# GpSimd rounds each head's queries, keys and values; ScalarE reads both halves of the value products

**Profiler page.** How to read it: one execution, slowest core, us unless ns; L and a number is a source line. 1 busy time by engine, 2 the same in 40 slices (tenths; PEclk the granted TensorE clock), 3 DMA queues, 4 the chain that set the end, 5 groups by cost and what they waited for, 6 DMA issues and landing times.

```text
span 808.9 us, 10771 instructions
## 1 busy us (share of the span) xinstructions
PE 775.9 (96%) x3744; PEld 652.2 (81%) x3744; DVE 360.2 (45%) x524; ACT 437.8 (54%) x795; POOL 396.3 (49%) x359
## 2 busy tenths in 40 slices
PE   3899999999999779999999999999999999999997
PEld 2798998998988667888888888888888888888886
DVE  2688888888887223224222422232222322222222
ACT  2588887887887234445444544454444444444443
POOL 3224675585475576445445444444444454454451
PEclk9999999999999989999999999999999999999999
DMA  6657768869760623332333333323333423343321
GB/s 168 145 123 173 178 155 191 177 145 205 187 174 13 162 77 92 92 103 84 100 100 89 99 97 87 103 89 94 105 95 88 157 92 91 105 143 92 104 66 52
DMA packets 50485, 94.86 MB, mean 117 GB/s; under 512 B 11136, under 2 KB 13184, under 8 KB 50432
## 3 DMA queue, kind: packets, MB, share of 16 engines
q1 hardware_dynamic: 50432, 94.18, 44.3%
HBM read 66.06 MB, written 3.24 MB: 86 GB/s over the span
## 4 chain that ended last, share of the span: by engine, by line
PE 88%; POOL 3%; issue 3%; DMA 2%; DVE 2%; ACT 1%; SPq 1%; ACTq 0%; POOLq 0%; DVEq 0%
PE ring L779 32%; PE ring L803 8%; PE trans L803 8%; PE ring L801 8%; PE trans L801 8%; PE out_acc L762 7%; PE trans L743 7%; PE ring L731 4%; PE ring L732 4%; PE out_acc L718 3%; DMA y_qk<-lo 1%; POOL lo L309 1%; DVE neg_max L605 1%; POOL wo_lo L373 1%; DMA w_raw<-in_w_in 0%
## 5 line engine op out<-in xcount | busy, mean ns | idle before, releaser
L373 POOL TENSOR_TENSOR wo_lo<-w_raw,wo_hi 128x512 fp32r<-128x512 f32 x96 | 124.7, 1299 | 268.1 <-ACT wo_hi L517 268.1
L779 PE MATMUL ring<-x_hi,wi_hi 128*128 128x512 f32 x384 | 153.4, 400 | 8.5 <-POOL wi_lo L368 8.5
L779 PE MATMUL ring<-x_hi,wi_lo 128*128 128x512 f32 x384 | 152.7, 398 | 0.0
L779 PE MATMUL ring<-x_lo,wi_hi 128*128 128x512 f32 x384 | 152.6, 397 | 0.0
L524 ACT ACTIVATE act_raw<-ring 128x512 f32<-128x512 f32 x96 | 57.6, 600 | 149.8 <-PE ring L779 149.8
L368 POOL TENSOR_TENSOR wi_lo<-w_raw,wi_hi 128x512 fp32r<-128x512 f32 x96 | 125.1, 1303 | 5.6 <-ACT wi_hi L511 5.6
L476 ACT ACTIVATE probs<-ring,neg_max 128x768 f32<-128x768 f32 x96 | 86.7, 903 | 48.9 <-DVE neg_max L605 46.7
L605 DVE TENSOR_REDUCE neg_max<-ring 128x1 f32<-128x768 f32 x96 | 91.2, 950 | 40.1 <-PE ring L732 40.1
L666 DVE SCALAR_TENSOR_TENSOR act_raw<-act_raw,s_col 128x512 f32<-128x512 f32 x48 | 41.0, 855 | 151.5 <-ACT act_raw L524 151.5
L669 DVE SCALAR_TENSOR_TENSOR act_raw<-act_raw,ring 128x512 f32<-128x512 f32 x48 | 33.1, 689 | 161.0 <-ACT act_raw L524 161.0
L615 DVE TENSOR_TENSOR pt_lo<-trans,pt_hi 128x512 fp32r<-128x512 f32 x144 | 93.7, 678 | 3.1 <-ACT pt_hi L484 3.0
(11 more groups left out here) (85 smaller groups left out, 1324.9 us busy)
## 6 DMA issues: line engine op xcount, KB each, us to landing
w_raw<-in_w_in SPq DMA_DIRECT2D x96, 256.0 KB, 2.8
w_raw<-in_w_out SPq DMA_DIRECT2D x96, 256.0 KB, 2.6
raw<-in_qk SPq DMA_DIRECT2D x16, 384.0 KB, 3.2
x_qk<-hi SPq DMA_DIRECT2D x32, 192.0 KB, 4.2
y_qk<-hi SPq DMA_DIRECT2D x32, 192.0 KB, 4.8
y_qk<-lo SPq DMA_DIRECT2D x32, 192.0 KB, 5.1
inv_rows<-inv_dram SPq DMA_DIRECT2D x16, 384.0 KB, 4.9
v_raw<-in_v SPq DMA_DIRECT2D x16, 192.0 KB, 4.0
```

The source lines that it names most:

```text
L373: g.tensor_tensor(wo_lo[u % 2][:], w_raw[:, (2 * u + 1) % RW], words(wo_hi[u % 2][:]), ALU.subtract).then_inc(wo_lo_done, 1)
L779: m = mm(hid[u % 2], a[u % 2][:, w], c[:, x], start=n == 0, stop=n == 3 * KT - 1)
```

**Old kernel.**

| | before |
|---|---|
| median of 3 runs (lowest to highest) | 812.74 us (812.48 to 812.9) |
| the profiled execution: its time, its span | 810.8 us, 808.9 us |
| TensorE busy | 775.9 us (96%) |
| VectorE busy | 360.2 us (45%) |
| ScalarE busy | 437.8 us (54%) |
| GpSimd busy | 396.3 us (49%) |

**Task.**

```python
# q, k, v: (2, 8, 768, 64); x: 1536 tokens of 512; hidden layers of 2048
mask = q_bucket[:, :, :, None] == k_bucket[:, :, None, :]    # 6 hash bits each: sign of q @ proj, k @ proj
scores = np.where(mask, scale * np.matmul(q, k.transpose(0, 1, 3, 2)), -1e9)
attn = np.exp(scores - scores.max(-1, keepdims=True))
attn = attn / (attn.sum(-1, keepdims=True) + 1e-09)
x = np.matmul(attn, v)                                       # heads side by side: 1536 x 512
h = x @ w_in;  r = np.maximum(h, 0.0);  x = (s * (r * r) + b) @ w_out
h = x @ w_in2; x = (h * np.clip(h + 3.0, 0.0, 6.0) / 6.0) @ w_out2
```

**Patch.** Rounding a head's queries and keys (`split_high`) and its values (`values_high`) moves from ScalarE to GpSimd, which already takes the remainders (`split_low`, `values_low`). In GpSimd's list `split_high` and `split_low` stand at step 3 instead of `split_low` at step 4. The second half of the value products is read by ScalarE at step 5 (`read_products(h - 1, 1)`) and no longer by VectorE; for the last head it comes after `wo_high(1)` in ScalarE's list.

```diff
@@ -301,12 +301,26 @@
                 g.tensor_scalar(raw[h % 2][:], raw[h % 2][:], q_scale[:], 1.0, ALU.mult, ALU.mult
                                 ).then_inc(scaled, 1)
 
+            def split_high(h):
+                pool.wait_ge(scaled, h + 1)
+                if h:
+                    pool.wait_ge(parts_placed[(h - 1) % 2], ((h - 1) // 2 + 1) * 96)
+                    pool.wait_ge(z_ready, 2 * h)
+                    pool.wait_ge(lo_done, h)
+                g.tensor_copy(hi[:], raw[h % 2][:]).then_inc(hi_done, 1)
+
             def split_low(h):
                 pool.wait_ge(hi_done, h + 1)
                 if h:
                     pool.wait_ge(parts_placed[(h - 1) % 2], ((h - 1) // 2 + 1) * 96)
                     pool.wait_ge(z_ready, 2 * h)
                 g.tensor_tensor(lo[:], raw[h % 2][:], words(hi[:]), ALU.subtract).then_inc(lo_done, 1)
+
+            def values_high(h):
+                pool.wait_ge(v_loaded[h % 2], h // 2 * 16 + 16)
+                if h >= 2:
+                    pool.wait_ge(pv_ready, 2 * h - 2)
+                g.tensor_copy(v_two[h % 2][:, :, own(h)], v_raw[h % 2][:]).then_inc(v_hi_done, 1)
 
             def values_low(h):
                 pool.wait_ge(v_hi_done, h + 1)
@@ -392,10 +406,12 @@
                             pattern=[[1, P]], channel_multiplier=-1).then_inc(consts_done, 1)
             pool.wait_ge(cols_done, 2)
             scale_queries(0)
+            split_high(0)
             split_low(0)
             g.memset(words(pt_hi[:, :, P:BW]), 1.0).then_inc(ones_done, 1)
             g.memset(words(pt_lo[:, :, P:BW]), 0.0).then_inc(ones_done, 1)
             scale_queries(1)
+            split_high(1)
             split_low(1)
             scale_queries(2)
             for i in range(NU):
@@ -412,9 +428,11 @@
                     inverses(h - 1)
                 if t == 2 and h % 2 == 0 and h >= 4:
                     add_mean(pair)
-                if t == 4 and h + 2 < NH:
+                if t == 3 and h + 2 < NH:
+                    split_high(h + 2)
                     split_low(h + 2)
                 if t == 5:
+                    values_high(h)
                     values_low(h)
                 if t == 5 and h % 2 == 0 and h >= 4:
                     x_low(pair)
@@ -460,14 +478,6 @@
         def _(act):
             sc = nc.scalar
 
-            def split_high(h):
-                act.wait_ge(scaled, h + 1)
-                if h:
-                    act.wait_ge(parts_placed[(h - 1) % 2], ((h - 1) // 2 + 1) * 96)
-                    act.wait_ge(z_ready, 2 * h)
-                    act.wait_ge(lo_done, h)
-                sc.activation(hi[:], raw[h % 2][:], ACT.Copy).then_inc(hi_done, 1)
-
             def exponential(u):
                 at = slice(u, u + 1)
                 act.wait_ge(max_done, u + 1)
@@ -483,20 +493,15 @@
                     act.wait_ge(pv_ready, 2 * (h - 1) + (1 if 4 * g + 3 < 18 else 2))
                 sc.activation(pt_hi[:, *blocks(n)], turned_at(n), ACT.Copy).then_inc(pt_hi_done, 1)
 
-            def values_high(h):
-                act.wait_ge(v_loaded[h % 2], h // 2 * 16 + 16)
-                if h >= 2:
-                    act.wait_ge(pv_ready, 2 * h - 2)
-                sc.activation(v_two[h % 2][:, :, own(h)], v_raw[h % 2][:], ACT.Copy).then_inc(v_hi_done, 1)
-
-            def read_first_half(h):
-                act.wait_ge(pv_ready, 2 * h + 1)
+            def read_products(h, c):
+                act.wait_ge(pv_ready, 2 * h + c + 1)
                 if h % 2 == 0 and h >= 4:
                     act.wait_ge(x_lo_done, h // 2 - 1)
                 if h % 2 and h >= 3:
                     act.wait_ge(rest_odd, (h // 2) * 16)
                     act.wait_ge(odd_moved, (h // 2) * 16)
-                sc.activation(home(h)[:, 0:OW // 2], out_acc[:, 0:OW // 2], ACT.Copy).then_inc(c0_read, 1)
+                sc.activation(home(h)[:, c * (OW // 2):(c + 1) * (OW // 2)], out_acc[:, 0:OW // 2], ACT.Copy
+                              ).then_inc((c0_read, c1_read)[c], 1)
 
             def x_high(pair):
                 act.wait_ge(whole_done, pair + 1)
@@ -548,21 +553,17 @@
                             act.wait_ge(stored, blk * KT * 16)
                         sc.activation(result[:, m], acc[m][:], ACT.Copy).then_inc(copied_act, 1)
 
-            split_high(0)
-            split_high(1)
             for i in range(NU + LAG):
                 h, t = divmod(i, QT)
                 if t == 3 and h:
-                    read_first_half(h - 1)
+                    read_products(h - 1, 0)
+                if t == 5 and h:
+                    read_products(h - 1, 1)
                 if i < NU:
                     exponential(i)
                 if i >= LAG:
                     for n in groups_of(i - LAG):
                         turned_high(n)
-                if t == (3 if h else 4) and h + 2 < NH:
-                    split_high(h + 2)
-                if t == 4:
-                    values_high(h)
                 if t == 4 and h % 2 == 0 and 4 <= h:
                     x_high((h - 4) // 2)
                 if i == NU - 7:
@@ -573,8 +574,9 @@
                     wi_high(1)
             act.wait_ge(sb_loaded, 32)
             hidden(0)
-            read_first_half(NH - 1)
+            read_products(NH - 1, 0)
             wo_high(1)
+            read_products(NH - 1, 1)
             for u in range(1, NUNIT):
                 if u + 1 < NUNIT:
                     wi_high(u + 1)
@@ -614,15 +616,6 @@
                 dve.wait_ge(pt_hi_done, n + 1)
                 vec.tensor_tensor(pt_lo[:, *blocks(n)], turned_at(n), words(pt_hi[:, *blocks(n)]), ALU.subtract
                                   ).then_inc(pt_lo_done, 1)
-
-            def read_second_half(h):
-                dve.wait_ge(pv_ready, 2 * h + 2)
-                if h % 2 == 0 and h >= 4:
-                    dve.wait_ge(x_lo_done, h // 2 - 1)
-                if h % 2 and h >= 3:
-                    dve.wait_ge(rest_odd, (h // 2) * 16)
-                    dve.wait_ge(odd_moved, (h // 2) * 16)
-                vec.tensor_copy(home(h)[:, OW // 2:OW], out_acc[:, 0:OW // 2]).then_inc(c1_read, 1)
 
             vec.memset(q_scale[0:HD], SCALE).then_inc(cols_done, 1)
             vec.memset(q_scale[HD:P], 1.0).then_inc(cols_done, 1)
@@ -647,8 +640,6 @@
                     hash_bits(h + 1, 0)
                 if t == 1 and h and h + 1 < NH:
                     hash_bits(h + 1, 1)
-                if t == 5 and h:
-                    read_second_half(h - 1)
                 if i < NU:
                     row_max(i)
                 if i > LAG:
@@ -697,8 +688,6 @@
 
             for u in range(NUNIT):
                 hidden(u)
-                if u == 0:
-                    read_second_half(NH - 1)
                 if u % NF == 0 and u:
                     read_acc(u // NF - 1)
             read_acc(2 * NBLK - 1)
```

**Forecast.** TensorE was taken to bound the attention, losing short waits for VectorE and GpSimd. 812.7 us less 3 (start) and 3 (steady heads), plus 0.5 (passage), gave about 807.2 us, between 803.5 and 811.0 us.

**Outcome.** Run time stayed within half a per cent, down by 0.27%.

| | before | after |
|---|---|---|
| median (lowest to highest), 6 runs each | 812.64 us (811.69 to 812.90) | 810.54 us (809.15 to 811.34) |
| ratio, 95% interval | | 0.9973 (0.9960 to 0.9986) |
| the profiled execution: its time, its span | 810.8 us, 808.9 us | 811.34 us, 809.6 us |

The change makes the kernel faster by 2.1 us; 5.4 us were forecast. The two profiled executions alone would say the opposite, 0.7 us more span: the one of before was faster than all six timed ones of its kernel, the one of after is the slowest of its six. So the traces are used for where time goes in a stretch, and the medians for the total.

The account below looks back on a forecast made before the run.

Parts of the forecast that it names:

- Its read of the bank may hold the hash products about 0.1 us: Steady heads: ScalarE's read of the second half may delay TensorE's hash products about 0.1 us, taken off the gain.
- the steady heads: Some 14 heads: 4 us gained by shorter waits for VectorE, 3 us net after the price of ScalarE's read.
- The 0.3 us per steady head from VectorE: Taking VectorE's 0.55 us read out before the head's boundary shortens TensorE's waits 0.3 us in some 14 heads: 4 us.
- The start: Head 2's remainder comes nearly 3 us earlier with GpSimd rounding; TensorE's 2.28 us idle vanishes: 3 us gained with the clock.
- The clock: At the start, perhaps 1 us of low clock after TensorE's pause vanishes too, within the 3 us gained.
- The passage to the networks: After the last head ScalarE's read delays rounding the third unit's weights; remainder, sum and DMA come later: 0.5 us lost.
- The end: After the passage, the networks were forecast not to change.
- The way to the other side: GpSimd's rounding takes 1.8 us, hash products wait longer every second head, passage loses 2 us: 814.5 us; slower, chance 0.08.

**Why the prediction was right in its direction and wrong in its size.**

The forecast was 807.2 us, 5.4 us faster; the measured median is 810.54 us, 2.1 us faster (812.64 us before, ratio 0.9973, 0.9960 to 0.9986). It lies inside the range of 803.5 to 811.0 us, but near its upper end, and the gain is well under half of what was forecast.

**The main cause.** The change is two moves, and they do not simply add up. Rounding queries, keys and values on GpSimd instead of ScalarE is what makes the kernel faster: with that move alone and the second half still read by VectorE it took 809.23 us, ratio 0.9958. The read on ScalarE at the place it was given does not add to this (both moves together: 810.54 us): ScalarE's list has the copy into `x_hi` (0.84 us) ahead of the read in even heads, TensorE's hash products need the bank that is being read, and in each of the heads 4, 6, 8, 10 and 12 they waited 0.69 us, which made these heads 15.38 us long instead of 14.7. With the read put ahead of that copy and nothing else altered, the waits were gone, all heads from head 3 on took 14.61 to 14.65 us and the kernel 806.29 us, ratio 0.9923. With the read alone moved to ScalarE, behind the values' rounding and the copy into `x_hi`, TensorE waited 0.36 us and 1.09 us in turn and the kernel took 818.38 us, ratio 1.0072. So the read's engine was not the fault, but what stood ahead of it there.

**"Its read of the bank may hold the hash products about 0.1 us" is the step that failed.** It gave every head the same 0.1 us, as if the read followed the rounding of the turned block at once. In the odd heads this was nearly so: the weight load waited 0.16 us. In the even heads the copy into `x_hi` stands between, and the price was 0.90 us at the weight load, 0.69 us at the matmul. The trace of before showed that copy at 150.02 us, right behind the values' rounding; taking the rounding away left it as the next thing ahead of the read. Five times 0.7 us are 3.5 us. With it, and with less from VectorE than was forecast, the steady heads turned from a gain of 3 us into a loss: from head 3 to head 15 the changed kernel took 179.47 us and the kernel before 176.65 us. That is 5.8 us beside the forecast in one term, more than the 3.3 us by which the total missed. So the total is nearer than its terms, and by luck: the forecast had nothing for the two places after the last head that made good part of it (below).

**The 0.3 us per steady head from VectorE** were too much as well. After the hash products TensorE reached the next value products 0.24 us sooner (4.50 us after the hash products' weight load instead of 4.74 us), but the read's 0.16 us went off again, and odd heads went from 14.70 to 14.65 us only. With the better order all heads took nearly the same 14.65 us. Over 14 heads that is about 0.7 us, where 4 us were forecast before the read's price, 3 us with it. In the delayed heads part of VectorE's time could not be used at all: before it made the hash bits it stood idle 0.77 us for the hash products.

**The start** had the right mechanism and twice its size: 3 us were forecast, and the hash products of head 2 ran 1.54 us earlier. The rounding on GpSimd cost what was expected (0.83 us; 0.91 had been taken), but it could not start before 27.10 us, when the DMA of head 1's low parts had landed, so 1.04 of the 2.28 us of waiting remained. The clock did not gain: it was 0.66 of full speed between 30 and 35 us in the trace of after, as in that of before, behind a pause of TensorE in both. And the first hash products of all came 0.35 us later (8.11 instead of 7.76 us), for a reason given in the last section.

**The passage to the networks** was forecast to lose 0.5 us. ScalarE did wait for the last read until 265.76 us and rounded the third unit's weights at 266.15 instead of 261.65 us. But the remainder of these weights then took 1.29 us instead of 1.73 us, and the sum behind it came no later than before: from GpSimd's inverses of the last head to the DMA behind the sum it was 10.21 us in the trace of after (260.28 to 270.49 us) and 10.25 us in that of before (259.54 to 269.79 us). This term was nought, and a little before it 0.55 us were gained: from head 15's hash products to the networks' first unit the kernel took 29.79 us instead of 30.34 us.

**The end** was forecast not to change. From the start of the last unit to the end of the span it took 13.13 us in the trace of before and 12.04 us in that of after, 1.1 us less, with the same instructions; the wait for the last stores was 1.8 us instead of 2.8 us. All three kernels in which ScalarE reads the second half show the 12.04 us, and all three traces in which VectorE does show 13.05 to 13.13 us. Why is open.

**The way to the other side** was a rounding as slow as the subtraction on GpSimd, 1.8 us. It took 0.83 us, and with the rounding alone moved every head stayed at 14.70 us; the engine's longer list never ended a wait that mattered.

**What stays open.** With the rounding alone moved the hash products of head 15 ran at 221.68 us, 2 us before those of the kernel before (223.57 and 223.71 us in two traces), out of a gain of 3.0 to 3.4 us. The changed kernel was 1.3 us behind there and yet is 2.1 us faster by the medians. The passage and the end give back 1.6 us of this; the rest falls between the networks' first and twelfth unit, which took 76.5 and 78.0 us in two traces of one and the same kernel and 77.5 us in that of after, and is not settled.

**What to carry to other kernels.**

When work is moved to an engine that has time, look at what stands directly ahead of it in that engine's list, in every variant of the loop body and not only in the one that was read: here a copy of 0.84 us in every second head. Something that frees a shared buffer belongs ahead of work that nobody is waiting for, and the price of a wrong order is a wait on the engine that bounds, times the repeats. A change made of two moves is best measured in both parts, and in both orders: the read's move alone cost 6.2 us, on top of the rounding's move about 1 us, and one step further up in the list it gained 2.9 us. The exchange of the read and the copy was worth about 4 us.

**What the runs showed of the hardware.**

In these traces VectorE's short operations on SBUF took longer while GpSimd worked. At the start VectorE makes two sets of four operations on 64x6 elements; in the trace of before, where GpSimd idled from 4.86 to 5.82 us, and in that of after, where its rounding and subtraction follow at once:

```profile
4.29 0.93 DVE L634 TENSOR_SCALAR proj_w<-proj_raw 64x6 fp32r<-64x6 f32 x4 [3.25 <-DMA proj_raw<-in_proj]
...
5.25 0.50 DVE L637 SCALAR_TENSOR_TENSOR proj_w<-proj_raw,proj_w 64x6 fp32r<-64x6 f32 x4
```

```profile
4.30 1.61 DVE L627 TENSOR_SCALAR proj_w<-proj_raw 64x6 fp32r<-64x6 f32 x4 [3.26 <-DMA proj_raw<-in_proj]
4.98 0.82 POOL L310 CAST hi<-raw 128x768 fp32r<-128x768 f32 x1
5.89 1.80 POOL L317 TENSOR_TENSOR lo<-raw,hi 128x768 fp32r<-128x768 f32 x1
5.94 2.12 DVE L630 SCALAR_TENSOR_TENSOR proj_w<-proj_raw,proj_w 64x6 fp32r<-64x6 f32 x4
```

The first set took 1.61 us instead of 0.93 us. The second took 2.12 us instead of 0.50 us, ended after GpSimd's subtraction (8.06 and 7.69 us), and now released the first hash products. The same second set took 0.50 us in the run with the read alone moved and 2.12 us in the two others with GpSimd's rounding. That GpSimd is the cause was not tried by itself, but the kernels fall into two groups by where the rounding stands. The Trainium skill, GPSIMD Engine Reference, section Specifications, says that GpSimd shares its SBUF interfaces with VectorE and that VectorE's instructions with two SBUF inputs, or in a two-port mode, contend for them. The second set has two SBUF inputs, and the traces agree with their 0.50 and 2.12 us. The first set has one, and no view here shows in which mode it ran.

VectorE's subtraction of the turned blocks, with one input in PSUM and one in SBUF, hardly changed: 678 ns on average before and 681 ns after, with GpSimd 20 us busier.
